# Weight sums made ahead by GpSimd through DRAM, in a Strassen-Winograd two-layer MLP behind pooled attention

### What does this kernel compute?

```
# q, k, v: (8, 8, 576, 64); keys and values are averaged over groups of 8 rows first
attn = softmax(q @ mean8(k).T / sqrt(64));  x = (attn @ mean8(v)) as rows (4608, 512)
h = x @ w_in1  (512 x 2048);   x = (h * sigmoid(h)) @ w_out1  (2048 x 512)
h = x @ w_in2;                 out = (h * clip(h + 3, 0, 6) / 6) @ w_out2
```

### What was edited?

GpSimd makes the sums of the weights of phases 1 and 3 (all eight pairs) and of phase 2 (six of eight pairs) ahead of time. A half pair at a time is loaded to a new stage buffer `w_stage`, summed, and stored to a DRAM tensor `w_dram`: 28 halves during blocks 1 to 7 of phase 0, four a block, and 16 during phase 2, two a block. `load_w` then loads weights and sums together, 896 KB a pair instead of 512 KB. The splits of three pairs of phase 2, formerly GpSimd's, go to VectorE. The order of gated values in their slot changes so that one wait of `add_g` goes. Places where weights and gated values are rounded and split move, and the first two loads of gated values of layer 0 are issued somewhat earlier.

```diff
-G_LAST_ROUND = {1: [0], 2: [1], 3: [2]}
-W_LAST_ROUND = {6: [0], 8: [1], 11: [2], 12: [3], 15: [4]}
+G_LAST_ROUND = [{1: [0], 2: [1], 4: [2]}, {3: [0], 4: [1], 6: [2]}]
+W_LAST_ROUND = {5: [0], 7: [1], 9: [2], 11: [3], 13: [4], 15: [5]}
...
+SUMMED = {1: NP, 2: 6, 3: NP}
+HALVES = [(ph, p, i) for ph in (1, 2, 3) for p in range(SUMMED[ph]) for i in range(2)]
+HALVES_FIRST = 4
...
-W_BY_POOL = (4, 6, 7)
...
 def load_w(ph, p):
-                if ph % 2:
-                    sp.dma_start(raw.rearrange("p (f n) -> p f n", f=2), w_out_rows[layer][:, 2 * p:2 * p + 2, :])\
+                if ph and p < SUMMED[ph]:
+                    sp.wait_ge(half_stored, 16 * STORED_HALVES[ph, p, 1])
+                    sp.dma_start(w_raw[:, p], w_dram[ph - 1, p]).then_inc(w_loaded[p], 16)
...
+            def store_half(j):
+                ph, p, i = HALVES[j]
+                dst = w_dram[ph - 1, p]
+                sp.wait_ge(half_summed, 4 * (j + 1))
...
+                for j in halves[:1]:
+                    load_half(j)
                 if s < FREE:
                     load_row(2 * s, range(2, H))
...
+                load_x(s + 1)
+                for j in halves[:1]:
+                    store_half(j)
...
             def add_g(n):
-                b11, b12, b21, b22, t3, t2, t4 = (g_in(n)[:, i * HB:(i + 1) * HB] for i in range(7))
+                t3, b22, b12, b11, b21, t2, t4 = (g_in(n)[:, i * HB:(i + 1) * HB] for i in range(7))
                 pool.wait_ge(g_loaded[n % PAIRS % SLOTS], 16 * loads_of_slot(n))
-                nc.gpsimd.tensor_tensor(t3, b22, b12, ALU.subtract).then_inc(g_added, 1)
-                pool.wait_ge(g_added, 4 * n + 1)
+                nc.gpsimd.tensor_tensor(t3, b22, b12, ALU.subtract)
...
+            def sum_half(j):
+                a11, a21, a12, a22, s3, s2, s4 = (w_stage[:, i * P:(i + 1) * P] for i in range(7))
+                n = 4 * j
+                pool.wait_ge(half_loaded, 32 * (j + 1))
+                nc.gpsimd.tensor_tensor(s3, a11, a21, ALU.subtract).then_inc(half_summed, 1)
...
-                for i in range(3):
-                    add_g(n + i)
-                for p in range(NP - 1):
-                    sums(ph, p)
-                add_g(n + 3)
-                add_g(n + 4)
-                sums(ph, NP - 1)
-                for j in range(SLOTS, PAIRS - 1):
-                    add_g(n + j)
...
+            for i in range(PAIRS):
+                add_g(i)
+            sum_x(NB)
+            for p in range(SUMMED[2], NP):
+                sums(2, p)
+            for s in range(NB + 1, 2 * NB):
+                sum_x(s)
+                for j in range(2):
+                    sum_half(len(HALVES) - 2 * NP + 2 * (s - NB - 1) + j)
+            for i in range(PAIRS):
+                add_g(PAIRS + i)
```

More of the change, by code:

```diff
@@ L99 @@
 BEFORE, USED = bank_uses()
-G_LAST_ROUND = {1: [0], 2: [1], 3: [2]}
-W_LAST_ROUND = {6: [0], 8: [1], 11: [2], 12: [3], 15: [4]}
[L106 to L111, removed]
+G_LAST_ROUND = [{1: [0], 2: [1], 4: [2]}, {3: [0], 4: [1], 6: [2]}]
+W_LAST_ROUND = {5: [0], 7: [1], 9: [2], 11: [3], 13: [4], 15: [5]}
+G_LAST_SPLIT = [{2: [0], 3: [1], 5: [2]}, {5: [0], 11: [1]}]
+W_LAST_SPLIT = [{6: [0], 8: [1], 10: [2], 12: [3], 14: [4]}, {8: [0], 14: [1]}]
+SECOND_ROUND = [("w", 6), ("w", 7), ("g", 3), ("g", 4)]
+SECOND_SPLIT = [[("w", 5), ("w", 6), ("w", 7), ("g", 3), ("g", 4)],
+                [("g", 2), ("w", 2), ("w", 3), ("w", 4), ("g", 3), ("w", 5), ("g", 4), ("w", 6),
+                 ("g", 5), ("w", 7), ("g", 6)]]
+SECOND_AHEAD = [5, 7]
+SUMMED = {1: NP, 2: 6, 3: NP}
+HALVES = [(ph, p, i) for ph in (1, 2, 3) for p in range(SUMMED[ph]) for i in range(2)]
+HALVES_FIRST = 4
+STORED_HALVES = {}
+_n = 0
+for _ph, _p, _i in HALVES:
+    _n += 1 if _ph % 2 else 2
+    STORED_HALVES[_ph, _p, _i] = _n
 W_FIRST_ROUND = {1: [3], 3: [4], 5: [5], 6: [6], 8: [7]}
 W_FIRST_SPLIT = {1: [2], 3: [3], 5: [4], 7: [5], 9: [6], 11: [7]}
-W_TWO_ROUND = {1: [2], 2: [3], 4: [4], 5: [5], 6: [6], 10: [7]}
-W_TWO_SPLIT = {1: [2], 3: [3], 7: [5]}
-W_BY_POOL = (4, 6, 7)
+W_TWO_ROUND = {0: [3], 2: [4], 4: [5], 6: [6], 8: [7]}
+W_TWO_SPLIT = {1: [3], 4: [4], 6: [5], 8: [6], 10: [7]}
 X_PARTS = (2, 0, 1, 3)
@@ L147 @@
     PARTLY.append(PARTLY[-1] + (1 if _t >= FIRST and 0 < SPANS[_t][1] < ROWS[_t % CT] else 0))
-PRODUCTS = [("P1", 0, 0, 2, 0), ("P7", 4, 4, 2, 1), ("P2", 2, 2, 0, 0), ("P6", 5, 5, 0, 1),
-            ("P4", 3, 6, 1, 0), ("P5", 1, 1, 1, 1), ("P3", 6, 3, 3, 0)]
+PRODUCTS = [("P1", 0, 3, 2, 0), ("P7", 4, 0, 2, 1), ("P2", 2, 4, 0, 0), ("P6", 5, 5, 0, 1),
+            ("P4", 3, 6, 1, 0), ("P5", 1, 2, 1, 1), ("P3", 6, 1, 3, 0)]
 OPENS = ("P1", "P2", "P4", "P3")
@@ L163, in build @@
     g_dram = nc.dram_tensor("hidden", (LAYERS, NB, NP, P, 2 * BLK), fp32, kind="Internal").ap()
+    w_dram = nc.dram_tensor("summed_weights", (3, NP, P, WB), fp32, kind="Internal").ap()
     x_rows = x_dram.rearrange("(j p) n -> p j n", p=P)
@@ L254, in build @@
         three = sb(ctx, "three", [P, 1])
+        w_stage = sb(ctx, "w_stage", [P, WB // 2])
         ab = [ctx.enter_context(nc.psum_tensor(f"att{i}", [P, 512], fp32)) for i in range(2)]
@@ L277, in build @@
         w_loaded = [sem(f"w_loaded{i}") for i in range(NP)]
+        half_loaded = sem("half_loaded")
+        half_stored = sem("half_stored")
         kv_loaded = [sem(f"kv_loaded{i}") for i in range(2)]
@@ L293, in build @@
         w_summed = sem("w_summed")
+        half_summed = sem("half_summed")
         g_added = sem("g_added")
@@ L339, in build @@
         w_split = sem("w_split")
-        w_split_pool = sem("w_split_pool")
         u2_done = sem("u2_done")
@@ L386, in wait_w @@
         def wait_w(engine, ph, p):
[L389 to L393, removed]
+            engine.wait_ge(w_split, NP * ph + p + 1)
         def x_blocks():
@@ L440, in load_w @@
                 raw = w_raw[:, p, :8 * P]
-                if ph % 2:
-                    sp.dma_start(raw.rearrange("p (f n) -> p f n", f=2), w_out_rows[layer][:, 2 * p:2 * p + 2, :])\
-                        .then_inc(w_loaded[p], 16)
+                if ph and p < SUMMED[ph]:
+                    sp.wait_ge(half_stored, 16 * STORED_HALVES[ph, p, 1])
+                    sp.dma_start(w_raw[:, p], w_dram[ph - 1, p]).then_inc(w_loaded[p], 16)
                 else:
@@ L446, in load_w, with load_half @@
                         .then_inc(w_loaded[p], 16)
+            def load_half(j):
+                ph, p, i = HALVES[j]
+                if j:
+                    sp.wait_ge(half_stored, 16 * STORED_HALVES[HALVES[j - 1]])
+                if ph % 2:
+                    for f in range(2):
+                        src = w_out_rows[ph // 2][:, 2 * p + f].rearrange("p (c i n) -> p c i n", c=2, i=2)[:, :, i]
+                        sp.dma_start(w_stage[:, 2 * f * P:2 * (f + 1) * P].rearrange("p (c n) -> p c n", c=2), src)\
+                            .then_inc(half_loaded, 16)
+                else:
+                    for k in range(2):
+                        sp.dma_start(w_stage[:, 2 * k * P:2 * (k + 1) * P],
+                                     w_in_rows[ph // 2][:, 2 * k + i, 2 * P * p:2 * P * (p + 1)]).then_inc(half_loaded, 16)
+            def store_half(j):
+                ph, p, i = HALVES[j]
+                dst = w_dram[ph - 1, p]
+                sp.wait_ge(half_summed, 4 * (j + 1))
+                if ph % 2:
+                    sp.dma_start(dst.rearrange("p (b i n) -> p b i n", b=7, i=2)[:, :, i],
+                                 w_stage[:].rearrange("p (b n) -> p b n", b=7)).then_inc(half_stored, 16)
+                else:
+                    sp.dma_start(dst[:, :8 * P].rearrange("p (k i n) -> p i k n", k=2, i=2)[:, i],
+                                 w_stage[:, :4 * P].rearrange("p (k n) -> p k n", k=2)).then_inc(half_stored, 16)
+                    sp.dma_start(dst[:, 8 * P:].rearrange("p (b i n) -> p b i n", b=3, i=2)[:, :, i],
+                                 w_stage[:, 4 * P:].rearrange("p (b n) -> p b n", b=3)).then_inc(half_stored, 16)
             def load_x(s):
@@ L491, in load_g @@
                 sp.wait_ge(g_stored[n % 3], 16 * (n // 3 + 1))
-                sp.dma_start(g_in(n)[:, :8 * P], g_dram[layer, blk, p]).then_inc(g_loaded[j % SLOTS], 16)
+                sp.dma_start(g_in(n)[:, HB:5 * HB], g_dram[layer, blk, p]).then_inc(g_loaded[j % SLOTS], 16)
             def store_y(r, i):
@@ L538, in _ @@
                 last = s == NB - 1
+                halves = range(HALVES_FIRST * (s - 1), HALVES_FIRST * s) if 0 < s < NB - 1 else range(0)
                 if s:
                     store_g(NP * s - 1)
-                if last:
-                    for i in range(2):
-                        load_g(i)
+                for j in halves[:1]:
+                    load_half(j)
                 if s < FREE:
                     load_row(2 * s, range(2, H))
-                if not last:
-                    load_x(s + 1)
                 if last:
```

(101 more changed lines are left out.)

### Where does the old version spend its time?

One profiled execution on the slowest core, in us unless ns is written; L12 is line 12 of the kernel. 1 busy time (PEld: TensorE's weight loads), 2 busy tenths in 40 slices (PEclk: granted clock), 3 DMA queues, 4 the chain that ended last, 5 costly groups with the idle time before them and its releaser, 6 DMA issues.

```text
span 1716.0 us, 33580 instructions
## 1 busy us (share of the span) xinstructions
PE 1638.1 (95%) x13953; PEld 1609.0 (94%) x13953; DVE 1130.5 (66%) x1499; ACT 783.7 (46%) x1015; POOL 1040.3 (61%) x1078
## 2 busy tenths in 40 slices
PE   8899999999998899999999899999998799999998
PEld 7799999899998899999999799999998799999998
DVE  7786766676756665666666876777767755655664
ACT  4666756665745433333333544444435333333332
POOL 5845434544007998888889811111117998888984
PEclk8899999999999999999999999999998899999999
DMA  9344454555335433434445333333334333434342
GB/s 227 86 125 151 134 179 138 159 152 157 126 139 181 146 121 128 131 128 129 144 140 165 111 124 124 132 127 137 146 147 152 121 118 128 132 127 132 127 135 87
DMA packets 132919, 235.74 MB, mean 137 GB/s; under 512 B 50848, under 2 KB 68256, under 8 KB 132768
## 3 DMA queue, kind: packets, MB, share of 16 engines
q1 hardware_dynamic: 89888, 221.28, 38.5%
q10 hardware_dynamic: 42880, 12.32, 3.0%
HBM read 134.61 MB, written 98.96 MB: 136 GB/s over the span
## 4 chain that ended last, share of the span: by engine, by line
PE 75%; POOL 8%; DVE 7%; issue 3%; ACT 3%; DMA 3%; ACTq 0%; SPq 0%; DVEq 0%
PE att L727 4%; PE att L728 4%; PE att L729 4%; PE xy L816 3%; PE xy L818 3%; PE xy L817 3%; PE att L818 3%; PE att L817 3%; PE att L816 3%; PE zw L727 3%; PE acc L727 3%; PE zw L728 3%; PE zw L729 3%; PE acc L729 3%; PE acc L728 3%
## 5 line engine op out<-in xcount | busy, mean ns | idle before, releaser
L1409 DVE TENSOR_TENSOR g_slot<-g_raw,g_slot 128x1792 fp32r<-128x1792 f32 x144 | 342.8, 2390 | 297.7 <-ACT g_slot L1097 297.7
L1097 ACT ACTIVATE g_slot<-g_raw 128x1792 fp32r<-128x1792 f32 x144 | 244.9, 1701 | 442.2 <-POOL g_raw L620 442.1
L620 POOL TENSOR_TENSOR g_raw<-g_raw 128x256 f32<-128x256 f32 x144 | 266.2, 1849 | 11.3
L614 POOL TENSOR_TENSOR g_raw<-g_raw 128x256 f32<-128x256 f32 x144 | 122.2, 849 | 161.4 <-DMA g_raw<-hidden 160.3
L647 POOL TENSOR_TENSOR kv_stage<-kv_stage 72x256 f32<-72x256 f32 x104 | 85.0, 817 | 158.3 <-DMA kv_stage<-in_v_dram 112.1
L628 POOL TENSOR_TENSOR x_sum<-x_raw 128x512 f32<-128x512 f32 x9 | 12.6, 1405 | 221.6 <-DMA x_raw<-first_layer_t 221.6
L616 POOL TENSOR_TENSOR g_raw<-g_raw 128x256 f32<-128x256 f32 x144 | 130.6, 907 | 11.3
L618 POOL TENSOR_TENSOR g_raw<-g_raw 128x256 f32<-128x256 f32 x144 | 129.9, 902 | 11.3
L1328 DVE SCALAR_TENSOR_TENSOR g_raw<-relu,g_raw 128x1024 f32<-128x1024 f32 x72 | 96.6, 1342 | 46.1 <-ACT relu L1038 46.0
L1038 ACT ACTIVATE relu<-g_raw,three 128x1024 f32<-128x1024 f32 x72 | 82.9, 1152 | 54.7 <-DVE g_raw L1322 54.6
L816 PE MATMUL xy<-w_hi,g_slot 128*128 128x256 f32 x288 | 83.0, 288 | 13.6 <-DVE g_slot L1409 10.6
(11 more groups left out here) (286 smaller groups left out, 6662.9 us busy)
## 6 DMA issues: line engine op xcount, KB each, us to landing
hidden<-g_raw SPq DMA_DIRECT2D x144, 512.0 KB, 2.8
g_raw<-hidden SPq DMA_DIRECT2D x144, 512.0 KB, 3.4
first_layer_t<-y_out SPq DMA_DIRECT2D x18, 512.0 KB, 4.3
x_raw<-first_layer_t SPq DMA_DIRECT2D x9, 1024.0 KB, 6.7
out_dram<-y_out SPq DMA_DIRECT2D x18, 512.0 KB, 3.8
w_raw<-in_moe_w_in_dram SPq DMA_DIRECT2D x16, 512.0 KB, 6.2
w_raw<-in_moe_w_out_dram SPq DMA_DIRECT2D x16, 512.0 KB, 4.1
kv_stage<-in_v_dram SPq DMA_DIRECT2D x56, 144.0 KB
```

Source lines behind the costliest of these rows:

```text
L614: nc.gpsimd.tensor_tensor(t3, b22, b12, ALU.subtract).then_inc(g_added, 1)
L620: nc.gpsimd.tensor_tensor(t4, b21, t2, ALU.subtract).then_inc(g_added, 1)
L1097: nc.scalar.activation(g_hi(n), g_in(n), ACT.Copy).then_inc(g_rounded, 1)
L1409: nc.vector.tensor_tensor(g_lo(n), g_in(n), g_hi(n).bitcast(fp32), ALU.subtract).then_inc(g_split, 1)
```

### What were the times without the change?

| quantity | value |
| --- | --- |
| median time | 1720.84 us |
| profiled execution, time / span | 1717.78 us / 1716.0 us |
| TensorE busy | 1638.1 us (95%) |
| VectorE busy | 1130.5 us (66%) |
| GpSimd busy | 1040.3 us (61%) |
| ScalarE busy | 783.7 us (46%) |
| mean granted TensorE clock | 0.978 |
| moved by DMA | 235.74 MB |

### Faster or slower?

The edit cost 4.0% of the run time.

The changed kernel takes 1793.04 us (median of 4 runs, 1790.55 to 1796.05) against 1723.24 us for the kernel before (4 runs). The ratio is 1.0401, 95% interval 1.0363 to 1.0438: slower by 4%, about 70 us.

What follows compares the result with a forecast made beforehand. TensorE was taken as full inside phases, so only changes of phase could gain: 6, 5, 12 and 5 us, less about 4 us of costs, net 24 us, giving about 1697 us, range 1670 to 1720 us.

Steps and rivals of the forecast that it cites:

- What can be won: At the changes of phase: 76, 81 and 128 matmuls missing, worth 9.1, 9.7 and 15.3 us, with GpSimd's weight sums as cause.
- The forecast gain: Across the changes of phase: 6, 5 and 12 us won, and 5 us more in neighbouring windows.
- its 12 us: At the last change of phase (2 to 3): 12 of the 15.3 us lost there would be won.
- its 5: At the middle change of phase (1 to 2): 5 of 9.7 us won, as VectorE takes over three splits there.
- which was to give 6: At the first change of phase (0 to 1): 6 of the 9.1 us lost there would be won.
- Its 9.1 us of missing matmuls: At the first change of phase: 427 matmuls instead of 503, 76 missing at 0.119 us each.
- "Nothing in the change touches" the inside of a phase: Inside a phase TensorE is full, 503 matmuls in 60 us at clock 1.00, and the change leaves that alone.
- GpSimd's busy time, 29 of 60 us: In phase 0 GpSimd was taken to have room for 28 halves at about 2.2 us, 62 us over seven blocks.
- the term of about 4 us for the costs: SyncE's queue waiting for half sums, 896 KB weight loads and more phase 0 transfers together cost about 4 us.
- The strongest way to the other side: Queue blocks in seven phase 0 blocks, TensorE starves some 5 us each, about 1735 us; slower by over 0.5% given 0.10.

### Why was the prediction wrong?

**The main cause.** The loads and stores of the weight sums, half a pair ("a half") at a time, were put into one ordered queue together with everything that phase 0 lives on. SyncE stands in that queue until GpSimd has pooled the last heads and summed the half, and then until the store has landed, and meanwhile issues neither stores of gated values nor heads for GpSimd. Phase 0 grew by 103.8 us, from 563.2 to 667.0 us. With the same transfers and the same sums at other places in the queue (and one half summed before two heads instead of after them) it took 585.2 us, so 81.8 of the 103.8 us were places, not work. The whole kernel then took 1711.33 us, against 1793.04 us as changed and 1717.76 us for the kernel before, measured beside it. With the transfers and sums added to the kernel before and nothing tied between SyncE and GpSimd, phase 0 grew by 14.3 us; the remaining 7.7 us (103.8 - 81.8 - 14.3) were not settled.

**What can be won: right in size, its cause not taken apart.** It was said that TensorE is full inside a phase and that time can be won only at the changes of phase, where GpSimd's weight sums stand between the sums of gated values. After the change 25.9 us were gone behind the end of phase 0 (4.4, 16.5 and 5.0 us in the three stages), and 29.0 us with the transfers moved (5.8, 17.5 and 5.7 us). The forecast gain was 28 us: 6 and 5 at the first two changes, 12 at the last, 5 in neighbouring windows. The sum was right. Counted in missing matmuls at 0.119 us each, the change from phase 1 to 2 gave 10.4 us (147 missing before, 60 after) and the one from phase 2 to 3 gave 12.9 us (282 and 174). So the last change came out near its 12 us, the middle one gave twice its 5, and about 2.6 us are left for the first, which was to give 6; a part of that one lies in phase 0, where it can't be told from the loss. Its 9.1 us of missing matmuls had been counted against the 503 of a full window of phase 3, though the first 23 us of that window were still phase 0, where a full window has 565. TensorE's wait for split gated values at the last change fell from 10.6 to 4.5 us in total. That the weight sums were the cause fits this, but is not shown: the order of gated values, the splits on VectorE and the places of rounding changed with them, and none was run alone.

**"Nothing in the change touches" the inside of a phase: wrong for phase 0.** The same text moved 28 halves into phase 0 and checked them against GpSimd's busy time, 29 of 60 us. That GpSimd had room was true and told nothing. Its busy time from 360 to 420 us was 29.26 us before and 27.27 us after the change, and the DMA share stayed 0.53. What ran out was the slack of the queue: from 120 to 480 us SyncE had stood 157.7 us waiting for the gate (ScalarE's last step on the hidden values) before its stores of gated values, and after the change 4.6 us.

**The step that failed: the term of about 4 us for the costs.** It named the right thing, SyncE's queue standing for half sums ahead of stores of gated values, together with larger weight loads and more transfers, and put all of it at 4 us. In phase 0 alone it measured 103.8 us, of which 81.8 us went with the places in the queue. The strongest way to the other side that was put beside the forecast, a blocked queue at 5 us a block in seven blocks and 1735 us in all, had the mechanism, at a third of the price: 103.8 / 7 is 14.8 us a block. Two things were left out. First, the stands are round trips in series. In the changed kernel's chain of waits at 251 us, the end of the last sum, 4.36 us for the store to land, 1.2 us of issuing loads, 0.6 us for a store of gated values and 3.74 us for the next heads follow one another before GpSimd has work again. That is 10 us, where each half had been priced at its 2.2 us of sums. Second, GpSimd's idle time and SyncE's are the same loop seen from two sides, so neither looks busy while both are held.

**The clock made it worse.** From 120 to 480 us the granted clock was 1.00 before and 0.88 after, and the matmuls fell from 3390 to 2543. In that stretch TensorE waited 69.5 us for VectorE's gated values and attention tiles (35.7 and 33.8 us); its idle time was 70.5 us (360 - 289.49), 61 us more than before (360 - 350.56 = 9.4). The missing 847 matmuls are worth about 90 us, an estimate at the 0.106 us each of the kernel before (360 / 3390). By this estimate some 29 us are not idle time but matmuls run at the lower clock. The granted clock goes between two levels, 1.2 and 2.4 GHz, and fell in the windows with the waits. The Trainium skill (TensorE: Matmul & The Clock Gate, "HAM oscillation — how this bites in real kernels") describes such a loss in a kernel whose TensorE waits for DMA between its groups of matmuls; the trace agrees as to the loss, with 0.88 in the stretch, though here the waits are for VectorE.

**How large a stand is does not give its cost.** With the transfers moved but each reload placed right behind its store, SyncE stood 64.7 us for landings from 120 to 480 us, and phase 0 was only 14.8 us longer than without. Three stands a block for pooled heads added to the kernel before, 66.6 us, cost 8.6 us, from one trace. The first took 46.5 of 61.0 us of slack before the gate, the second 59.2 of 157.7 us. In the changed kernel, with 4.6 us left, moving three of a block's four loads (and its fourth store) took 23.9 us of standing away (145.0 to 121.1, sums and landings together) and gave 18.0 us back. Three kernels are too few for a law, but standing time was cheap while there was slack and cost most of its length where there was hardly any. Nor can slack be subtracted like a budget: the 145.0 us of stands in the changed kernel are less than the 157.7 us of slack in the same stretch before, and yet phase 0 grew by 103.8 us.

### What carries over to other kernels?

Before putting work with a wait into an in-order queue, measure the slack of that queue, not the busy share of the engine that does the work: it is the time that the queue waits for the producer of its most urgent transfer (here 157.7 us for the gate). It tells where to look, not what a stand will cost. Place each transfer so far behind its producer that the wait is over when the queue gets there, which needed no more buffers here and was worth 82 us. When idle GpSimd is to do work through DRAM, price a piece at the round trip of load, sums, store and landing, and ask what else stands in that queue meanwhile.

### What did the runs show that was not expected?

- The added transfers and sums alone, with SyncE and GpSimd not waiting for each other over them, made the kernel 1.2% slower (1735.76 against 1718.6 us), though from 120 to 480 us the DMA engines were busy for 0.64 of the time (0.49 before) and GpSimd for 197.17 of 360 us (141.88 before). Neither was full.
- Waits at the same three places a block can nearly disappear into slack: 66.6 us of added stands for pooled heads lengthened phase 0 by 8.6 us, in one trace.
- Issuing is cheap beside standing. In the changed kernel's chain of waits at 255 us the two issues of a half's load take 0.55 and 0.61 us, while from 120 to 480 us SyncE stood 103.6 us at one line of stores, 16 times. The Trainium skill (DMA: Bandwidth & Descriptors, "Issuing engines are not separate DMA queues") says that starting transfers from several engines saves only the time to initiate them, usually small. The issue times agree with that. Here it is the standing wait, not the issue, that costs. Whether a second queue for the halves would take it off the other transfers was not tried.
